# Moving the first splits of u and down tiles, the next phase's weight splits, and one block's normalisation

## The chip, the cores and the metric

One core of a Trainium2 chip. The metric is the device time of one execution in microseconds (us). Engines: PE is TensorE (matmuls; PEld its weight loads), DVE is VectorE, ACT is ScalarE, POOL is GpSimd, SP is SyncE, which here only starts DMAs.

## The reference: what is computed

```python
# attention: q, k, v (4, 8, 576, 64), s (4, 8, 576)
scores = q @ k^T / 8 ; cum = cumsum(max(s, 0))
scores = where(causal, -1e9, scores + min(-(cum_i - cum_j), 0))
attn = exp(scores - rowmax) / (rowsum + 1e-9)
x = (attn @ v) laid out as (2304 tokens, 512)
# two MLPs, one after the other; the first normalises its rows
xn = x / sqrt(mean(x*x) + 1e-6) * rms_g
y = (silu(xn @ w_gate) * (xn @ w_val)) @ w_out      # d_ff = 1536
out = (silu(y @ w2_gate) * (y @ w2_val)) @ w2_out
```

All of it is float32. The kernel keeps that precision by splitting each operand into a high and a low part of the matmul's faster format: ACT copies the high part, DVE or POOL subtracts it from the source for the low part, and PE makes three matmuls (high by high, high by low, low by high) for each product.

## The kernel before

**Blocks and phases.** The 2304 tokens are cut into four blocks of 384, 384, 768 and 768. A block passes through the two MLPs in two phases, so there are phases 0 to 7: phases 0 to 3 for the two small blocks, phases 4 and 5 for the third block, 6 and 7 for the fourth. Each phase has a gate part (12 steps j over d_ff in pieces of 128) and a down part (12 steps f over the same pieces). In phases 4 to 7 a gate step ("cycle") is seven products P1 to P7 of a Winograd form of the 2x2 block product, 6 matmuls each, 42 in a cycle. It works on sums and differences of blocks of the input (B11, B12, B21, B22 and T1 to T4, each split into high and low: `split_hi` on ACT, `split_lo` on DVE, the differences by `make_t` on DVE) and of the weights (S1 to S4, made by POOL).

**Order.** One list, `order`, is made by a planner and walked by all engines; each does the parts that fall to it, in the order of the list, with semaphores between them. Attention (16 pairs of heads, `attention_order`) is woven (`weave`) into phases 0 to 3 so that PE alternates between the two; the last attention element stands between the down steps 0 and 1 of phase 3. `SQ` of pair 4n+3 ends the row sums of squares of the n-th of the four sequences. The third block needs sequences 1 and 2, so its sums are ready after pair 11; its normalisation stands after pair 15.

**Names in the list.** `WA` splits A11, A12 and S2 of one weight step (ACT high, DVE low) and lets POOL make S2, S3, S4 and the sum that becomes S1 (lines 955 to 962); `WB` splits S3, S4, S1 and A22 (ACT high L1381, POOL low L968). `WO` splits one tile of the down weights (ACT L1242, POOL L881) and `US` one row tile of u, the result of a gate step (ACT L1253, DVE L996); in the down part `D` with f does both for f + 2. `R` sums squares over partitions (PE L1551) and takes the square root (ACT L1316), `RV` the reciprocal (DVE L1075), `XN` multiplies one quarter of one half of the block (DVE L1117), `XW` and `Y` split the input blocks of a first and of a second MLP. `P1` to `P7` also name the work on a product: ACT copies P1, P6 and P7 out of PSUM (L1388, L1397, L1404), DVE adds (L1171, L1181, L1191), ACT takes Tanh (L1410, L1416), DVE multiplies (L1196, L1201, L1204, L1214). `DL` finishes one accumulator of the down part. In the PE rows L1608 are the seven products, L1456 the down matmuls, L1568 the gate and value matmuls of the small blocks.

**Where the touched pieces stand before.** In each gate part of phases 4 to 7 the first two `WO` and `US` stand in cycles 5 and 6. The next phase's `WA` steps 0 and 1 stand in cycles 10 and 11, its `WB` step 0 in cycle 11 and `WB` step 1 behind down step 0. The third block's `R`, `RV`, `XN` and the first splits stand in the down part of phase 3; its last input splits (`XW` 4 to 6) stand among the first products of phase 4, as in phase 6. The last split of phases 5 and 7 (B22) stands ahead of cycle 0.

**Rings.** Transposed probabilities, transposed q and k and the outputs of attention go through two PSUM banks in turn (`RING`; a bank is free when DVE has counted `ring_done`). Raw weights come by DMA into a ring of three tiles, of four from phase 4 on; SP starts the next load into a tile when the splits that read it are done, and waits for that in the order of the list. The split down tiles and u tiles have rings of three.

## Time and profile before

| | us |
|---|---|
| median of 3 runs (1163.79 to 1166.65) | 1164.44 |
| the profiled execution | 1162.97 |
| its span in the trace | 1160.9 |
| PE busy | 1079.3 (93%) |
| DVE busy | 808.0 (70%) |
| POOL busy | 732.1 (63%) |
| ACT busy | 643.4 (55%) |

The span runs from the first to the last instruction; the execution's own time is 2.1 us longer. Matmuls are pipelined and their ends are modelled. "Idle before" in a row is the time for which that engine did nothing ahead of it, and the name behind the arrow is who ended it. Positions in the trace: phase 3 ends at about 581 us, gate parts of phases 4 to 7 begin at about 581, 726, 871 and 1014, their down parts at 676, 819, 964 and 1106.

### The profile page before, as it was taken

What the parts mean: (1) busy time and instruction counts of PE and PEld (TensorE: products, weight loads), DVE (VectorE), ACT (ScalarE), POOL (GpSimd) and SP (SyncE); (2) the same over time, 40 slices, a digit from 0 to 9 for tenths busy, and PEclk for the clock granted to TensorE, in tenths of its full rate; (3) what the DMA queues carried; (4) which work ended last, traced back from release to release, by engine and by line L of the source; (5) the groups of instructions that cost most, each with busy time, mean ns of one, the idle gap of its engine ahead of it and who ended that gap; (6) DMA issues with size and microseconds to landing.
All of it is one profiled execution on the core that took longest, in us unless ns stands there. A gap on an engine that the chain in (4) does not pass through costs nothing.

```text
span 1160.9 us, 19619 instructions
## 1 busy us (share of the span) xinstructions
PE 1079.3 (93%) x6180; PEld 990.3 (85%) x6180; DVE 808.0 (70%) x1512; ACT 643.4 (55%) x1391; POOL 732.1 (63%) x774
## 2 busy tenths in 40 slices
PE   5876999999899999998699999999999999999998
PEld 4655999997699888986489999999789999999986
DVE  6877557546676776667868863889776895478842
ACT  5775556646466666665356543665445654355533
POOL 3664768567466786677568873488644886358721
PEclk9986999999999999999799999999999999999999
DMA  6633455444344644322312331023221233111211
GB/s 172 154 93 80 122 140 154 111 132 124 116 128 131 155 121 127 114 83 74 97 57 73 91 92 55 19 73 92 91 90 39 72 92 91 55 38 57 90 37 55
DMA packets 184069, 109.96 MB, mean 95 GB/s; under 512 B 64864, under 2 KB 163168, under 8 KB 183968
## 3 DMA queue, kind: packets, MB, share of 16 engines
q1 hardware_dynamic: 181536, 108.12, 32.8%
q8 instruction: 51, 0.84, 0.3%
q10 hardware_dynamic: 2432, 0.59, 0.2%
q14 instruction: 50, 0.41, 0.1%
HBM read 103.88 MB, written 4.79 MB: 94 GB/s over the span
## 4 chain that ended last, share of the span: by engine, by line
PE 34%; issue 7%; DVE 5%; POOL 5%; ACT 3%; DMA 0%; DVEq 0%; ACTq 0%; POOLq 0%; SPq 0%
PE psum L1456 18%; PE psum L1608 16%; POOL s L955 1%; POOL s L960 1%; ACT a_sp L1381 1%; POOL raw L958 1%; DVE a_sp L1162 1%; POOL a_sp L968 1%; DVE th L1201 1%; DVE u_raw L1204 1%; ACT a_sp L1373 0%; DVE sq_sum L1075 0%; DVE x_t L1019 0%; DMA out<-u_gate_val 0%; ACT th L1410 0%
## 5 line engine op out<-in xcount | busy, mean ns | idle before, releaser
L1608 PE MATMUL psum<-b_sp,a_sp 128*128 128x384 f32 x2016 | 356.0, 335 | 18.0 <-ACT p L1388 15.1
L1608 PEld LDWEIGHTS psum<-b_sp,a_sp 128*128 128x128 f32 x2016 | 348.6, 188 | 25.0 <-issue 19.3
L1568 PE MATMUL psum<-xs,gv_sp 128*128 128x384 f32 x1152 | 238.1, 348 | 0.0
L881 POOL TENSOR_TENSOR wo_sp<-raw,wo_sp 128x512 fp32r<-128x512 f32 x96 | 137.6, 1435 | 122.7 <-ACT wo_sp L1242 122.7
L996 DVE TENSOR_TENSOR u_sp<-u_raw,u_sp 128x384 fp32r<-128x384 f32 (+1 forms) x96 | 134.1, 1399 | 102.6 <-ACT u_sp L1253 101.8
L1568 PEld LDWEIGHTS psum<-xs,gv_sp 128*128 128x128 f32 x1152 | 193.9, 188 | 8.1 <-issue 4.6
L1456 PE MATMUL psum<-wo_sp,u_sp 128*128 128x512 f32 x648 | 161.9, 409 | 16.3 <-DVE u_sp L996 15.4
L1456 PEld LDWEIGHTS psum<-wo_sp,u_sp 128*128 128x128 f32 x648 | 124.4, 194 | 50.9 <-DVE u_sp L996 19.8
L874 POOL TENSOR_TENSOR gv_sp<-raw,gv_sp 128x1024 fp32r<-128x1024 f32 x48 | 115.2, 2399 | 71.7 <-ACT gv_sp L1235 70.6
L1456 PE MATMUL psum<-u_sp,wo_sp 128*128 128x384 f32 x864 | 159.0, 340 | 1.1 <-POOL wo_sp L881 0.8
L1456 PEld LDWEIGHTS psum<-u_sp,wo_sp 128*128 128x128 f32 x864 | 148.2, 188 | 3.4 <-issue 2.6
L1242 ACT ACTIVATE wo_sp<-raw 128x512 fp32r<-128x512 f32 x96 | 60.0, 625 | 99.4 <-PE psum L1456 94.4
L1033 DVE TENSOR_TENSOR pt_lo<-psum,pt_hi 128x384 fp32r<-128x384 f32 (+3 forms) x160 | 77.3, 483 | 45.4 <-ACT pt_hi L1291 45.1
L968 POOL TENSOR_TENSOR a_sp<-s,a_sp 128x512 fp32r<-128x512 f32 x48 | 66.5, 1386 | 59.0 <-ACT a_sp L1381 59.0
L915 POOL TENSOR_SCALAR probs<-probs,rden 128x576 f32<-128x576 f32 (+2 forms) x144 | 79.7, 565 | 33.1 <-DVE rden L1070 32.7
L1291 ACT ACTIVATE pt_hi<-psum 128x384 fp32r<-128x384 f32 (+3 forms) x160 | 68.7, 435 | 48.4 <-PE psum L1513 47.9
L1307 ACT ACTIVATE probs<-probs,neg_max 128x576 f32<-128x576 f32 (+2 forms) x144 | 82.9, 582 | 10.9 <-DVE neg_max L1061 10.8
L1513 PE MATMUL psum<-ident,probs 128*128 128x128 f32 x400 | 73.6, 287 | 14.9 <-DVE pt_lo L1033 7.5
L1513 PEld LDWEIGHTS psum<-ident,probs 128*128 128x128 f32 x400 | 52.1, 147 | 26.4 <-issue 23.3
L1410 ACT ACTIVATE th<-gate 128x384 f32<-128x384 f32 x48 | 25.2, 526 | 88.9 <-DVE gate L1171 88.8
L955 POOL TENSOR_TENSOR s<-raw 128x256 f32<-128x256 f32 x48 | 43.4, 905 | 46.0 <-DVE a_sp L1162 46.0
L1061 DVE CUSTOM_DVE_ANT_0 probs<-psum,cum_bc 128x512 f32<-128x512 f32 (+3 forms) x128 | 57.4, 485 | 20.2 <-POOL cum_bc L900 12.2
(111 smaller groups left out, 1715.9 us busy)
## 6 DMA issues: line engine op xcount, KB each, us to landing
raw<-in_moe_w_gate SPq DMA_DIRECT2D x96, 256.0 KB, 3.1
raw<-in_moe_w_val SPq DMA_DIRECT2D x96, 256.0 KB, 3.4
raw<-in_moe_w_out SPq DMA_DIRECT2D x96, 256.0 KB, 3.0
cum_bc<-cum_scratch SPq DMA_DIRECT2D x32, 288.0 KB, 4.4
cum_tail<-cum_scratch SPq DMA_DIRECT2D x32, 144.0 KB, 3.8
v_raw<-in_v SPq DMA_DIRECT2D x32, 128.0 KB, 2.4
q_raw<-in_q SPq DMA_DIRECT2D x30, 128.0 KB, 2.5
k_raw<-in_k SPq DMA_DIRECT2D x30, 128.0 KB, 2.5
```

What stands on the lines that cost most here:

```text
L874: nc.gpsimd.tensor_tensor(gv_sp[n % GV_RING][:, LO, :, :, :].rearrange(flat), raw_tiles("gv", n), gv_sp[n % GV_RING][:, HI, :, :, :].rearr ...
L881: nc.gpsimd.tensor_tensor(wo_sp[n % WO_RING][:, LO, :], raw_tiles("wo", n), wo_sp[n % WO_RING][:, HI, :].bitcast(FP32), ALU.subtract).then ...
L915: nc.gpsimd.tensor_scalar(x, x, rden[slot][:, hh:hh + 1], 1.0, ALU.mult, ALU.mult).then_inc(norm_done, 1)
L968: nc.gpsimd.tensor_tensor(a_blocks(n, LO, first, last), src, a_blocks(n, HI, first, last).bitcast(FP32), ALU.subtract).then_inc(wb_lo_done, 1)
L996: nc.vector.tensor_tensor(us[:, LO, :], u_raw(ph)[:, f, :], us[:, HI, :].bitcast(FP32), ALU.subtract).then_inc(u_lo_done, 1)
L1033: nc.vector.tensor_tensor(lo, src, hi.bitcast(FP32), ALU.subtract).then_inc(ring_done, 1)
L1291: nc.scalar.activation(hi, src, ACT.Copy).then_inc(ring_hi, 1)
L1307: nc.scalar.activation(x, x, ACT.Exp, bias=neg_max[slot][:, col:col + 1], scale=-1.0, accum_out=den[slot][:, hh:hh + 1]).then_inc(exp_done, 1)
L1456: mm = nc.tensor.matmul(o, lhs, rhs, start=start and (w, x) == PASSES[0], stop=stop and (w, x) == PASSES[-1])
L1513: mm = nc.tensor.transpose(psum[:, bank, x * P:(x + 1) * P], probs[slot][:, o + kb * P:o + kb * P + P], ident[:, :])
L1568: mm = nc.tensor.matmul(psum[:, bank, 0:W], w_sp[:, w, int(g), kt, :], x_sp[:, x, kt, c * W:(c + 1) * W], start=kt == 0 and (w, x) == PASS ...
L1608: mm = nc.tensor.matmul(psum[:, bank, 0:W], a_sp[n % GV_RING][:, w, A_PLACE[a_name], kt, :], b_sp[:, x, B_PLACE[b_name], kt, :], start=fre ...
```

## The change

- `WO`/`US` 0 go from cycle 5 to cycle 10, `WO`/`US` 1 from cycle 6 to cycle 11.
- `WA` is cut in two list elements (`WA`: A11, A12 and POOL's four sums; `WS`: the split of S2). The next phase's `WA`, `WS`, `WB` for steps 0 and 1 all stand behind down steps 0 to 5, one a step.
- The third block is normalised during attention of pairs 13 to 15. A new ring element `R2` (PE sum, ACT square root, DVE reciprocal of the first half of the columns) stands 27 attention elements behind `SQ` of pair 11, once for each half; then come, 9 elements apart, `RV2` twice (reciprocal of the other columns) and `XN` eight times.
- All input splits `XW` (0 to 7) of phases 4 and 6 stand in the down part ahead, with a finer plan; in phases 5 and 7 the split of B22 goes to a new `Y` 7 behind the value add (`C2`) of cycle 0.
- At `RV` ACT runs a Tanh of one column (`table_col`).
- The load of the first raw tile of phase 4 into the fourth place moves ahead with its wait for the end of attention, to down step 0 of phase 3.

```diff
     def prep_order(t):
...
-        xw = [("XW", t, n, 0) for n in range(4)]
-        plan = [[("R", t, 0, 0), ("R", t, 1, 0)], [("RV", t, 0, 0)], [("RV", t, 1, 0)], xn[0:3], xn[3:6], xn[6:8] + xw[0:1]]
-        plan += [[x] for x in xw[1:]]
-        if t == STAGE1:
-            for n, x in enumerate((("WA", 0), ("WB", 0), ("WA", 1))):
-                plan[2 * n + 1].append((x[0], t * MLPS, x[1], 0))
-        return plan
+        xw = [[("XW", t, n, 0)] for n in range(8)]
+        if t == STAGE1:
+            weights = [[(x, t * MLPS, n, 0)] for x, n in (("WA", 0), ("WS", 0), ("WB", 0), ("WA", 1), ("WS", 1))]
+            return [[], xw[0], xw[1] + weights[0], xw[2] + weights[1], xw[3], xw[4] + weights[2], xw[5], xw[6], xw[7]] + weights[3:]
+        return [[("R", t, 0, 0), ("R", t, 1, 0)], [("RV", t, 0, 0)], [("RV", t, 1, 0)], xn[:4], xn[4:]] + xw
...
     def step_order(ph):
...
-            else:
-                yield "XW", phases[ph][0], int(x[1]), 0
...
             yield "C2", ph, j, 0
-            if j + 2 < FT or not last:
-                yield ("WA",) + next_step(ph, j + 2) + (0,)
+            if j == 0 and phases[ph][1]:
+                yield "Y", ph, 7, 0
+            if j + 2 < FT:
+                yield "WA", ph, j + 2, 0
+                yield "WS", ph, j + 2, 0
+            elif j + 2 == FT:
+                yield "WO", ph, 0, 0
+                yield "US", ph, 0, 0
             if more:
                 yield "P6", ph, j + 1, 0
-            if j and (more or not last):
-                yield ("WB",) + next_step(ph, j + 1) + (0,)
-            if j in (5, 6):
-                yield "WO", ph, j - 5, 0
-                yield "US", ph, j - 5, 0
+            if j and more:
+                yield "WB", ph, j + 1, 0
             yield "P4", ph, j, 0
             if more:
                 yield "P2", ph, j + 1, 0
+            else:
+                yield "WO", ph, 1, 0
+                yield "US", ph, 1, 0
             yield "P3", ph, j, 0
...
     def phase_order(ph):
...
-            if f == 0 and winograd(ph) and ph + 1 < PHASES:
-                yield "WB", ph + 1, 1, 0
+            if f < 6 and winograd(ph) and ph + 1 < PHASES:
+                yield ("WA", "WS", "WB")[f % 3], ph + 1, f // 3, 0
...
+        if t + 1 == STAGE1:
+            at = now.index(("SQ", 3 * BATCH_PAIRS - 1, 0, 0)) + 1
+            norm = [("RV2", STAGE1, h, 1) for h in range(2)] + [("XN", STAGE1, h, c) for h, c in HALF_ROWS]
+            at += 3 * NORM_APART
+            now[at:at] = [("R2", STAGE1, h, 0) for h in range(2)]
+            for x in norm:
+                at += NORM_APART
+                now.insert(at, x)
...
-                elif kind == "R" and (a, b) == (STAGE1, 0):
+                elif kind == "d" and (a, b) == (STAGE1 * MLPS - 1, 0):
                     sp.wait_ge(ring_done, RINGS)
                     load_raw(raw_first4)
...
+                elif kind == "R2":
+                    dve.wait_ge(ring_hi, ring_use[kind, a, b, c] + 1)
+                    x = tok_cols(sq_sum, a, b)[:, 0:W // 2]
+                    nc.vector.reciprocal(x, x).then_inc(ring_done, 1)
+                elif kind == "RV2":
+                    x = tok_cols(sq_sum, a, b)[:, c * (W // 2):(c + 1) * (W // 2)]
+                    nc.vector.reciprocal(x, x).then_inc(rinv2_done, 1)
...
+                elif kind == "RV" and b == BLOCK_HALVES[a] - 1:
+                    nc.scalar.activation(table_col[:, :], eps_col[:, :], ACT.Tanh)
+                elif kind == "R2":
+                    n = ring_use[kind, a, b, c]
+                    act.wait_ge(ring_ready, n + 1)
+                    nc.scalar.activation(tok_cols(sq_sum, a, b), psum[:, ring_bank[n], 0:W], ACT.Sqrt, bias=eps_col[:, :], scale=1.0 / DM
+                                         ).then_inc(ring_hi, 1)
...
+                elif kind == "R2":
+                    pe.wait_ge(sq_added, 3 * BATCH_PAIRS)
+                    apart(pe)
+                    nc.tensor.matmul(psum[:, bank, 0:W], ones[:, :], tok_cols(sq_sum, a, b), start=True, stop=True).then_inc(ring_ready, 1)
```

## Rows read from the trace of the kernel before

**Rows 1.** The page's list of busy times: us, share of the span, instructions.

```profile
PE 1079.3 (93%) x6180; PEld 990.3 (85%) x6180; DVE 808.0 (70%) x1512; ACT 643.4 (55%) x1391; POOL 732.1 (63%) x774
```

**Rows 2.** Windows: stretch, length, busy us by engine, granted clock, DMA share, GB/s.

```profile
480.00:500.00 20.00, 20.00 (x135) 18.79 (x134) 14.49 (x40) 13.54 (x34) 13.37 (x16) 1.00 0.34 94
539.20:581.40 42.20, 29.28 (x96) 21.07 (x95) 34.12 (x33) 18.24 (x33) 25.12 (x20) 0.80 0.29 85
757.30:764.50 7.20, 7.20 (x43) 7.20 (x43) 6.28 (x10) 4.28 (x10) 6.06 (x7) 1.00 0.24 74
778.60:787.70 9.10, 7.57 (x43) 7.28 (x43) 8.63 (x11) 5.38 (x12) 8.16 (x8) 1.00 0.20 59
```

**Rows 3.** Timeline of PE, end of phase 3 and start of phase 4.

```profile
541.73 6.76 PE L1456 MATMUL psum<-wo_sp,u_sp 128*128 128x512 f32 x27
...
575.36 6.17 PE L1456 MATMUL psum<-wo_sp,u_sp 128*128 128x512 f32 x18 [4.04 <-DVE u_sp L996]
581.37 6.40 PE L1608 MATMUL psum<-b_sp,a_sp 128*128 128x384 f32 x36
589.40 7.95 PE L1608 MATMUL psum<-b_sp,a_sp 128*128 128x384 f32 x42 [1.63 <-ACT p L1388]
```

**Rows 4.** Timeline of PE in phases 4 to 7: matmuls run on until an idle time.

```profile
635.33 7.52 PE L1608 MATMUL psum<-b_sp,a_sp 128*128 128x384 f32 x42 [1.14 <-ACT p L1388]
...
675.19 1.34 PE L1608 MATMUL psum<-b_sp,a_sp 128*128 128x384 f32 x6 [0.87 <-DVE u_gate_val L1181]
...
828.80 42.45 PE L1456 MATMUL psum<-wo_sp,u_sp 128*128 128x512 f32 x180
...
1021.51 43.92 PE L1608 MATMUL psum<-b_sp,a_sp 128*128 128x384 f32 x252 [0.88 <-ACT p L1388]
...
1075.48 29.38 PE L1608 MATMUL psum<-b_sp,a_sp 128*128 128x384 f32 x168 [1.56 <-ACT p L1388]
1105.09 1.33 PE L1608 MATMUL psum<-b_sp,a_sp 128*128 128x384 f32 x6 [0.23 <-DVE u_gate_val L1181]
```

**Rows 5.** Timeline of DVE in two cycles of phase 5, without and with the u split.

```profile
763.98 1.24 DVE L1162 TENSOR_TENSOR a_sp<-raw,a_sp 128x512 fp32r<-128x512 f32 x1
...
783.15 1.97 DVE L996 TENSOR_TENSOR u_sp<-u_raw,u_sp 128x768 fp32r<-128x768 f32 x1
```

**Rows 6.** Group: POOL's split of down tiles, 539 to 582 us; busy, mean ns, idle before.

```profile
L881 POOL TENSOR_TENSOR wo_sp<-raw,wo_sp 128x512 fp32r<-128x512 f32 x8 | 12.4, 1561 | 7.7 <-ACT wo_sp L1242 7.7
```

**Rows 7.** The page's DMA issues: count, KB each, us from issue to landing.

```profile
raw<-in_moe_w_val SPq DMA_DIRECT2D x96, 256.0 KB, 3.4
```

**Rows 8.** Timeline of ACT at the start of phases 5 and 6.

```profile
732.32 0.79 ACT L1266 ACTIVATE b_sp<-psum 128x768 fp32r<-128x768 f32 x1
733.01 0.48 ACT L1388 ACTIVATE p<-psum 128x384 f32<-128x384 f32 x1
...
876.19 1.28 ACT L1410 ACT_TABLE_LOAD   x1 [0.47 <-DVE gate L1171]
877.48 0.52 ACT L1410 ACTIVATE th<-gate 128x384 f32<-128x384 f32 x1
```

**Rows 9.** Groups of DVE instructions in the same stretch, same columns.

```profile
L1117 DVE SCALAR_TENSOR_TENSOR x_t<-x_t,g_col,sq_sum 128x384 f32<-128x384 f32 x8 | 9.0, 1167 | 0.0
L1019 DVE TENSOR_TENSOR x_t<-x_t 128x768 f32<-128x768 f32 x4 | 5.9, 1489 | 0.0
L1075 DVE RECIPROCAL sq_sum<-sq_sum 128x384 f32<-128x384 f32 x2 | 5.1, 2538 | 0.0
L1004 DVE TENSOR_TENSOR b_sp<-x_t,b_sp 128x768 fp32r<-128x768 f32 x5 | 4.6, 945 | 0.0
```

**Rows 10.** Timeline of POOL: its last work for attention.

```profile
541.72 1.42 POOL L933 TENSOR_TENSOR sq_sum<-sq_sum,sq 128x576 f32<-128x576 f32 x1 [0.20 <-POOL sq L929]
```

**Rows 11.** One line each: the multiply (ns min/median/max) and the partition sum.

```profile
L1117 DVE SCALAR_TENSOR_TENSOR x_t<-x_t,g_col,sq_sum x16: 604/606/1642, 553.4 to 849.5; 128x384 f32<-128x384 f32 x16
L1551 PE MATMUL psum<-sq_sum,ones x12: 483/486/979, 97.6 to 828.8; 128*128 128x384 f32 x12
```

More of the change, by code:

```diff
@@ L63, in attention_moe_program @@
     HALF_ROWS = ((0, 0), (0, 1), (1, 0), (1, 1), (1, 2), (1, 3), (0, 2), (0, 3))
-    SPLITS = (("B11", "B22", "T1", "T2", "B21", "T3", "T4"), ("B11", "T1", "T2", "B21", "T3", "T4", "B22"))
+    SPLITS = (("B11", "B22", "T1", "B21", "T2", "T3", "T4"), ("B11", "T1", "T2", "B21", "T3", "T4", "B22"))
     MADE = (("T1", "T3", "T2", "T4"), ("T1", "T2", "T3", "T4"))
@@ L240, in weave @@
         return got
-    RING = ("T", "Q", "PV0", "PV1")
+    RING = ("T", "Q", "PV0", "PV1", "R2")
+    NORM_APART = 9
     att = list(attention_order())
@@ L687, in first_use @@
                     eng.wait_ge(blocks_done, split_before(ph, name))
-            elif not winograd(before) and bank >= 4:
+            elif not winograd(before) and bank >= mlp_banks(before):
                 eng.wait_ge(z_done, 2 * UNITS)
                 eng.wait_ge(ring_done, RINGS)
-            elif bank in (rms_bank(phases[ph][0], 0), rms_bank(phases[ph][0], 1)):
+            elif not winograd(before) and bank >= accs(before):
+                eng.wait_ge(u_done, q0[ph])
+            elif winograd(before) and bank in (rms_bank(phases[ph][0], 0), rms_bank(phases[ph][0], 1)):
                 eng.wait_ge(rms_done, rms0[phases[ph][0]] + 2)
@@ L1156, in _ @@
                         split_lo(a, "T4")
+                    elif b == 7:
                         split_lo(a, "B22")
-                elif kind == "WA":
-                    n = step2(a, b)
-                    for x, (src, first, last) in enumerate(wa_blocks(n)):
-                        dve.wait_ge(wa_hi_done, 2 * n + x + 1)
-                        nc.vector.tensor_tensor(a_blocks(n, LO, first, last), src, a_blocks(n, HI, first, last).bitcast(FP32),
-                                                ALU.subtract).then_inc(wa_lo_done, 1)
+                elif kind in ("WA", "WS"):
+                    n, x = step2(a, b), int(kind == "WS")
+                    src, first, last = wa_blocks(n)[x]
+                    dve.wait_ge(wa_hi_done, 2 * n + x + 1)
+                    nc.vector.tensor_tensor(a_blocks(n, LO, first, last), src, a_blocks(n, HI, first, last).bitcast(FP32),
+                                            ALU.subtract).then_inc(wa_lo_done, 1)
                 elif kind == "P2":
@@ L1260, in split_hi @@
                     if name[0] == "B":
-                        act.wait_ge(xn_done, (rms0[phases[ph][0]] + 2) * KT)
+                        act.wait_ge(xn_done, (BLOCK_FIRST[phases[ph][0]] + 2) * KT)
                     else:
@@ L1348, in _ @@
                             act.wait_ge(ring_done, RINGS)
-                    for name in {0: ("B11",), 1: ("B22",), 2: ("T1",), 3: ("T2", "B21"), 4: ("T3",), 5: ("T4",)}.get(b, ()):
+                    for name in {0: ("B11",), 1: ("B22",), 2: ("T1",), 3: ("B21",), 4: ("T2",), 5: ("T3",), 6: ("T4",)}.get(b, ()):
                         split_hi(ph, name)
@@ L1358, in _ @@
                         nc.scalar.activation(x_block(phases[a][0], "B12"), y_block(a - 1, "B12"), ACT.Copy).then_inc(b12_taken, 1)
-                    for name in {0: ("B11",), 1: ("T1",), 2: ("T2",), 3: ("B21",), 4: ("T3",), 5: ("T4",), 6: ("B22",)}[b]:
+                    for name in {0: ("B11",), 1: ("T1",), 2: ("T2",), 3: ("B21",), 4: ("T3",), 5: ("T4",), 7: ("B22",)}.get(b, ()):
                         split_hi(a, name)
-                elif kind == "WA":
-                    n = step2(a, b)
-                    for x, (src, first, last) in enumerate(wa_blocks(n)):
-                        if x == 0:
-                            raw_here("gv", a * FT + b)
-                            if n == 0:
-                                act.wait_ge(ring_done, RINGS)
-                            if n >= GV_RING:
-                                act.wait_ge(p_ready["P2"], n - GV_RING + 1)
-                        else:
-                            act.wait_ge(s_made, 4 * n + 3)
-                        apart(act)
-                        nc.scalar.activation(a_blocks(n, HI, first, last), src, ACT.Copy).then_inc(wa_hi_done, 1)
+                elif kind in ("WA", "WS"):
+                    n, x = step2(a, b), int(kind == "WS")
+                    src, first, last = wa_blocks(n)[x]
+                    if x == 0:
+                        raw_here("gv", a * FT + b)
+                        if n == 0:
+                            act.wait_ge(ring_done, RINGS)
+                        if n >= GV_RING:
+                            act.wait_ge(p_ready["P2"], n - GV_RING + 1)
+                    else:
+                        act.wait_ge(s_made, 4 * n + 3)
+                    apart(act)
+                    nc.scalar.activation(a_blocks(n, HI, first, last), src, ACT.Copy).then_inc(wa_hi_done, 1)
                 elif kind == "WB":
```

28 lines of the change are left out of this document (16 added, 12 removed).

## The prediction

> **What bounds the kernel now.** I read the page first: PE is busy 93% of the span, DVE 70%, POOL 63% [rows 1]. So a change can gain only where PE stands still or is slowed, at most 81.6 us in all. Next I read the windows. In the attention stretch PE has no idle time though DVE is busy 14.5 of 20 us [rows 2]. From 539.2 to 581.4 it is otherwise: PE 29.3 of 42.2 us at a granted clock of 0.80, DVE 34.1 [rows 2]. The reader is to see the two kinds of loss there: idle and slow clock. PE's own timeline then shows where it waits. At the end of phase 3 the down matmuls come in runs with idle times ended by DVE's split of u, the last of them 4.04 us [rows 3]. In phases 4 to 7 PE runs on and stops at four kinds of place [rows 3, 4]: once early in cycle 0 (1.63 us in phase 4, 0.88 in phase 7; with 1.03 and 0.88 between), twice where the splits of cycles 5 and 6 stand (first 1.14, last 1.56; eight places, together 10.5 us), once ahead of the last P3 (0.87, in phase 7 only 0.23), and nowhere in the down parts.
>
> **Part 1, the first splits of u and down tiles.** A cycle without them takes 7.2 us with PE busy throughout and DVE busy 6.28 us, POOL 6.06; cycle 6 of phase 5 takes 9.1 us with DVE at 8.63, POOL at 8.16 [rows 2]. The added u split takes 1.97 us there [rows 5], more than DVE's 0.9 us of room. In cycle 10 the u split takes the place of a weight split of 1.24 us [rows 5] and a smaller one, and POOL makes one tile split in place of four sums; in cycle 11 there are no weight splits at all. DVE's sum in cycle 10 is at most 6.28 - 1.24 + 1.97 = 7.0 us, under 7.2, and the smaller split goes from it too. I cost the new places at nothing, the cover being PE's 42 matmuls; without it they cost what they cost now. All eight idle times go: **-10.5**. Bounds: 0 (they move along) and -10.5. The idle time ahead of the last P3 hangs on DVE's u row of the cycle before; phase 7, which has no next weights in cycles 10 and 11, shows 0.23 against 0.87 [rows 4]. The others become like it in part, since they keep a u split: I take half of 3 x 0.64, **-1.0** (bounds 0 and -1.9).
>
> **Part 2, the next weights in the down part.** Six `WA`/`WS`/`WB` elements go behind down steps 0 to 5. A down step of the large blocks is 18 matmuls of 42.45/180 = 0.236 us [rows 4], 4.2 us (24 shorter ones in the other MLP, about the same). DVE adds at most 1.24 us a step to a u split of 1.97 [rows 5], POOL four sums or two splits to a tile split of 1.56 [rows 6]. By the cycle, POOL's four sums and two splits are all its 6.06 us [rows 2], so a step gets at most about 3.7 more and comes to 5.3 us in two steps of six; the next is 1.6, and the tile ring is two steps ahead. Nothing: **0** (bounds 0 and 2 x 1.1 us for each of three down parts, 6.6). SP waits at each `WB` in its order; behind it stand only raw loads needed 3 or 4 steps later, and a load lands in 3.4 us [rows 7].
>
> **Part 3, the start of the gate parts.** P6 of step 1 waits for ACT's copy of P1. ACT does Tanh, then the split of B22 (0.79 us), then the copy; in phase 6 a table load of 1.28 us ahead of Tanh [rows 8]. With B22's split behind the value add the copy starts at 732.32 for 733.01: -0.7 in phases 5 and 7. In phase 6 the load goes to `RV` in the down part, where ACT idles: 1.28 us covers the 1.03, all of it goes. In phase 4 the load (the square root stands before it) and two splits leave the queue: the 1.63 [rows 3] go. Together **-4.1** (bounds -2, if B22's split now delays P3, and -4.4).
>
> **Part 4, the down part of phase 3.** The last u split on DVE ends about 0.2 us before the run of 18 at 575.36 [rows 3]; DVE works nearly without a break, so count its work ahead of that point. Away: two reciprocals (5.1) and eight multiplies (9.0) [rows 9], 14.1. Away too: the second weight step's splits, about 1.3, and the start is 2.5 us earlier, since PE's sums (539.2 to 541.7, the start of the first run [rows 3]) and the square roots no longer stand in front of the next tile and u splits. Added ahead of it: four block splits of 0.945 (T1, B21, T2, T3) and one difference of 1.49 [rows 9], 5.3. So 575.2 - 14.1 - 1.3 - 2.5 + 5.3 = 562.6, and the 18 last matmuls at 0.236 instead of 6.17 us [rows 3, 4] end at 566.8. Phase 4 starts there and not at 581.4: **-14.6**. Check by the others: PE alone needs 90 matmuls (27, 18, 18, 9, 18), 539.3 + 90 x 0.236 = 560.5; POOL is free of attention at 543.1 [rows 10], then has eight tile splits (12.4 [rows 6]) and, by a cycle's 6.06, one weight step's sums and splits: 561.6 for the last tile, about DVE's time. Three engines lie within 2 us of each other, so the sum cannot be better than -20.9. Its other end: POOL keeps all 7.7 us of waits for ACT [rows 6]: 543.1 + 12.4 + 6.1 + 7.7 + 4.2 = 573.5, -7.9. I take DVE's, since the waits are for down reads, which come earlier.
>
> **Part 5, what attention pays.** PE: two sums of two 0.48 us matmuls [rows 11], about 0.85 each: +1.7, no longer hidden by anything, since PE is full there. ACT: square root and back, two loads of 1.28, hidden like the rest of ACT's 13.5 of 20 us [rows 2]. DVE: four half reciprocals (5.1 together by [rows 9]) and eight multiplies, each between 0.60 and 1.64 us [rows 11], mean 1.17 under POOL's load [rows 9]: 14.1 us spread over some 65 us (two pairs of 30 us), which takes DVE from 14.5 to about 18.8 of 20 us at worst. Behind each stand the copies that free the two ring banks, and PE waits for these. Nothing in the trace shows this stretch so full; the bounds are 0 and all 14.1. PE has no idle time at 14.5, so most is covered; between the ends I take 2.5. The ring itself: sum 0.85, load 1.28, root 0.58, half reciprocal 1.27, 4 us until the first bank is free, while PE has two list elements of about 1.1 us each, a score product and an output product in front: no more than 1 us, inside the 2.5. The profile has an activation 0.01 us behind the end of its table load [rows 8]. The Trainium skill (ScalarE: Activation LUTs, What ACT_TABLE_LOAD costs) puts about 1.38 us of drain on top of the 1.28; by the page the first bank would be free 1.4 us later, and the sum up to 1.4 us worse; this trace does not show that drain. The part: **+4.2**, between +1.7 and +15.8.
>
> **The sum.** -10.5 - 1.0 + 0 - 4.1 - 14.6 + 4.2 = -26.0. Against the profiled execution's 1162.97 that is 1137.0; it lies 1.5 below the median of the runs shown, so the forecast is 1138.5, say **1138**.
>
> **Rivals.**
> A. The tile chain keeps its waits in phase 3's down part: -7.9 for -14.6, 1145. For it: POOL's work there is as long as DVE's. Against: the waits are ended by ACT, which loses the waits for the rows.
> B. Attention pays in full: +15.8 for +4.2, 1150. For it: DVE would be at 94%, in order, ahead of a ring of two; the multiply took up to 1.64 us when POOL worked. Against: no idle time at 72%. The Trainium skill (SBUF — State Buffer, Who interferes with whom) says that a DVE instruction with two SBUF inputs contends with a GpSimd instruction that reads SBUF; the spread of 0.60 to 1.64 us agrees, and by the page both engines would pay here.
> C. The cycles' idle times come again in cycles 10 and 11: 1149. For it: the same two splits by the same engines. Against: DVE's 7.0 us or less for 7.2.
> D. Slower than before: the raw ring. Down parts now mix two kinds of loads in four tiles, and SP waits for `WB` in order. The tile for down steps 8 and 9 goes into the place that `WB` 0 frees, some 15 us into the part (three steps and its splits), and is needed at 25: 10 - 3.4 [rows 7] leaves 6.6 us. Four down parts would each have to lose over 6.5 us for the gain of 26 to be gone, so `WB` 0 would have to end over 13 us late. 1170 in that case. Against it: the DMA engines are busy 24% in a cycle [rows 2].
> E. All engines fit in phase 3's down part as PE alone would, -20.9: 1132.
>
> **How the numbers follow.** Forecast 0.58 (its own range 1134 to 1143), A 0.13, B 0.12, C 0.08, E 0.04, D 0.03, and 0.02 for several of A, B and C together with the down parts' 6.6, which end near no change. A measurement here tells about 0.3% (3.5 us) from no change; all but D and the last are faster by more. Faster 0.95, same 0.02, slower 0.03. The range reaches to E's 1132 and to 1149, between A and B, which leaves out D, the mixture and most of B.
>
> **What would show it.** Phase 4's first product at about 567 + 4 = 571 in the new trace; no PE idle over 0.3 us in cycles 6 and 7; P6 of step 1 without a wait in phases 4 and 6; PE idle of 1 to 4 us more between 460 and 540; no PE idle in the down parts of phases 4 to 6; clock at full in 540 to 580. A table load next to the partition sums at about 461, and none at the start of phases 4 and 6. The prediction is wrong if attention stretches by over 8 us, or if the down part of phase 3 still takes over 35 us from the last attention output.

## The result, and the profile after

The changed kernel takes **1155.13 us** (median of 5 runs, 1151.81 to 1157.01), the kernel before beside it 1165.15 (5 runs, 1163.79 to 1166.7): a ratio of 0.9909, with a 95% interval of 0.9888 to 0.9929. The gain is 10 us where 26 were forecast, and 1155 lies outside the range of 1132 to 1149. The profiled execution took 1155.13 us as well, 7.8 less than the 1162.97 of the one before.

For every kernel I cut the span at the same three places of PE's own work: the first output product of pair 7 (at 270.6 us before, 271.8 after; ahead of it nothing is changed, and it comes 262.0 to 265.4 us after PE's first matmul in all kernels of the study, with no relation to their edits); the down matmul right behind the last attention output (538.43 and 551.24 us in the rows of the two kernels); and phase 4's first product (581.37 [rows 3] and 588.83). The three stretches are called attention, phase 3's down part, and the rest; the rest ends with PE's last matmul.

| us | attention | phase 3's down part | the rest |
|---|---|---|---|
| before | 267.9 | 42.9 | 575.5 |
| after | 279.4 | 37.6 | 560.4 |
| measured | +11.6 | -5.4 | -15.0 |
| forecast | +4.2 | -14.6 | -15.6 |

Together -8.8, and with 1.2 more ahead of pair 7 it is -7.6, the difference of the two spans (1160.9 and 1153.3).

Each stretch is read from one execution. The changed kernel and five others below whose list has the same order in attention have 278.1 to 279.8 us there; the kernel before and the two with its order have 266.9 to 267.9. So a difference of up to 1.7 us between two kernels' attention is not resolved by one pair of readings.

The page of the changed kernel, the line that answers [rows 1]:

```profile
PE 1084.1 (94%) x6180; PEld 996.5 (86%) x6180; DVE 797.2 (69%) x1514; ACT 651.4 (56%) x1396; POOL 736.4 (64%) x774
```

Windows of the changed kernel, columns as in [rows 2]: 20 us of attention, and phase 3's down part.

```profile
480.00:500.00 20.00, 19.64 (x124) 17.70 (x125) 15.11 (x39) 11.35 (x26) 11.72 (x18) 1.00 0.42 124
551.24:588.83 37.59, 26.93 (x96) 20.27 (x95) 30.36 (x25) 17.87 (x32) 26.69 (x20) 0.86 0.35 105
```

Timeline of PE in the changed kernel, from the end of phase 3 on. It answers [rows 3] and [rows 4].

```profile
551.24 5.04 PE L1489 MATMUL psum<-wo_sp,u_sp 128*128 128x512 f32 x21
557.71 4.36 PE L1489 MATMUL psum<-wo_sp,u_sp 128*128 128x512 f32 x18 [1.43 <-POOL wo_sp L893]
566.58 8.01 PE L1489 MATMUL psum<-wo_sp,u_sp 128*128 128x512 f32 x27 [4.51 <-POOL wo_sp L893]
576.97 3.66 PE L1489 MATMUL psum<-wo_sp,u_sp 128*128 128x512 f32 x9 [2.38 <-POOL wo_sp L893]
582.98 6.00 PE L1489 MATMUL psum<-wo_sp,u_sp 128*128 128x512 f32 x18 [2.35 <-DVE u_sp L1008]
588.83 6.41 PE L1645 MATMUL psum<-b_sp,a_sp 128*128 128x384 f32 x36
595.97 5.44 PE L1645 MATMUL psum<-b_sp,a_sp 128*128 128x384 f32 x30 [0.73 <-ACT p L1421]
...
604.10 73.15 PE L1645 MATMUL psum<-b_sp,a_sp 128*128 128x384 f32 x420 [0.20 <-ACT p L1421]
677.41 1.34 PE L1645 MATMUL psum<-b_sp,a_sp 128*128 128x384 f32 x6 [0.17 <-DVE u_gate_val L1206]
736.09 80.39 PE L1645 MATMUL psum<-b_sp,a_sp 128*128 128x384 f32 x462 [0.16 <-ACT p L1421]
...
862.15 8.71 PE L1489 MATMUL psum<-wo_sp,u_sp 128*128 128x512 f32 x36 [0.48 <-DVE u_sp L1008]
873.31 84.57 PE L1645 MATMUL psum<-b_sp,a_sp 128*128 128x384 f32 x486 [0.37 <-issue]
```

The reader sees two things. In the gate parts PE no longer stops in cycles 5 and 6: a run of 420, 462 or 486 matmuls goes up to the last P3, and the wait there is 0.17 where it was 0.87 [rows 4]. In phase 3's down part there are still four long waits and a slow clock, but three of them are now ended by POOL's tile split, where all (2.20, 2.52, 2.85 and 4.04 us) were ended by DVE's split of u [rows 3].

### The profile page after: what moved, and what is told of

Same layout as the page of the kernel before. It is cut to its first block, busy times and chain, and to the rows that moved or that the text cites. A ratio compares the mean times of both kernels' runs of the same rounds, so it can differ in the third digit from the quotient of the medians.

```text
span 1153.3 us, 19627 instructions
## 1 busy us (share of the span) xinstructions
PE 1084.1 (94%) x6180; PEld 996.5 (86%) x6180; DVE 797.2 (69%) x1514; ACT 651.4 (56%) x1396; POOL 736.4 (64%) x774
## 4 chain that ended last, share of the span: by engine, by line
PE 44%; DVE 5%; issue 2%; ACT 1%; POOL 1%; DMA 0%; ACTq 0%; DVEq 0%; SPq 0%; POOLq 0%
PE psum L1645 29%; PE psum L1489 15%; DVE u_sp L1008 1%; DVE x_t L1140 1%; DVE b_sp L1016 1%; DVE a_sp L1187 0%; DVE x_t L1031 0%; DVE sq_sum L1087 0%; DMA out<-u_gate_val 0%; ACT wo_sp L1267 0%; DVE u_gate_val L1216 0%; ACT u_sp L1278 0%; PE psum L1566 0%; POOL s L967 0%; ACT th L1449 0%
## 5 line engine op out<-in xcount | busy, mean ns | idle before, releaser
L893 POOL TENSOR_TENSOR wo_sp<-raw,wo_sp 128x512 fp32r<-128x512 f32 x96 | 135.2, 1412 | 103.7 <-ACT wo_sp L1267 103.7
L1008 DVE TENSOR_TENSOR u_sp<-u_raw,u_sp 128x384 fp32r<-128x384 f32 (+1 forms) x96 | 128.9, 1345 | 83.2 <-ACT u_sp L1278 82.4
L1489 PE MATMUL psum<-u_sp,wo_sp 128*128 128x384 f32 x864 | 162.1, 343 | 0.5 <-DVE u_raw L1117 0.3
L1489 PEld LDWEIGHTS psum<-u_sp,wo_sp 128*128 128x128 f32 x864 | 151.0, 189 | 3.2 <-issue 1.4
L967 POOL TENSOR_TENSOR s<-raw 128x256 f32<-128x256 f32 x48 | 51.8, 1079 | 46.2 <-DVE a_sp L1187 46.2
L1278 ACT ACTIVATE u_sp<-u_raw 128x384 fp32r<-128x384 f32 (+1 forms) x96 | 64.4, 671 | 0.0
```

The costliest lines, as they stand in the source:

```text
L893: nc.gpsimd.tensor_tensor(wo_sp[n % WO_RING][:, LO, :], raw_tiles("wo", n), wo_sp[n % WO_RING][:, HI, :].bitcast(FP32), ALU.subtract).then ...
L1008: nc.vector.tensor_tensor(us[:, LO, :], u_raw(ph)[:, f, :], us[:, HI, :].bitcast(FP32), ALU.subtract).then_inc(u_lo_done, 1)
L1489: mm = nc.tensor.matmul(o, lhs, rhs, start=start and (w, x) == PASSES[0], stop=stop and (w, x) == PASSES[-1])
```

## The experiments

All were made from the changed kernel; each ratio is to the kernel before in the same series, and the table at the end has all of them.

**The normalisation goes back into the down part**, the rest of the change stays.

```diff
-            return [[], xw[0], xw[1] + weights[0], xw[2] + weights[1], xw[3], xw[4] + weights[2], xw[5], xw[6], xw[7]] + weights[3:]
+            return [[("R", t, 0, 0), ("R", t, 1, 0)], [("RV", t, 0, 0)] + weights[0], [("RV", t, 1, 0)] + weights[1], xn[0:3],
+                    xn[3:6] + weights[2], xn[6:8] + xw[0], xw[1], xw[2], xw[3], xw[4] + weights[3], xw[5] + weights[4]] + xw[6:]
...
-        if t + 1 == STAGE1:
+        if False:
...
```

> The changed kernel with the third block's sums, roots, reciprocals and multiplies back in the down part of phase 3; all else of the change stays. The step from the last attention output to the first product of phase 4 took 42.9 us before the change and 37.6 after it, and attention up to that output ends 12.8 us later after it. Theory 1 (what is gained in the down part is less than what attention pays): faster than the changed kernel by 4 to 9 us, about 1149, with the last attention output within 2 us of the kernel before and 40 to 45 us from there to phase 4. Theory 2 (the sum of the prediction: the down part gives 14.6 and attention pays 4.2): slower than the changed kernel by about 10, 1165. Theory 3 (attention is late for another reason than the normalisation, such as the changed plan of phase 3): attention still ends over 6 us later than before.

Measured: 1146.54 us, ratio 0.985 (0.9828 to 0.9873). Attention 266.9, down part 40.1, the rest 560.5. The first theory's time, attention and down part all came out. So moving the normalisation is a loss: it costs attention 12.5 us and gives the down part 2.5. Of the kernels that leave nothing out this is the fastest, by 8.6 us over the changed one; its interval overlaps that of the next, the kernel with a cheap `R2` below.

**What attention pays for.** Four edits. First, the planner no longer counts 700 ns for each `R2`:

```diff
-        return {"Q": 436, "PV0": 916, "PV1": 860, "R2": 700}.get(kind, 10)
+        return {"Q": 436, "PV0": 916, "PV1": 860}.get(kind, 10)
```

> The changed kernel with R2 counted at 10 instead of 700 in the planner's costs, nothing else. In the changed kernel PE has idle times of 2.13, 0.89 and 1.49 us up to 60 us ahead of the first R2, which the kernel before and the one with the normalisation put back don't have, and a stretch of low clock. Theory 1 (the two costs of 700 shift how all of phases 2 and 3 are woven): those idle times go, and attention ends 3 to 6 us earlier than in the changed kernel. Theory 2 (what R2 does itself sets it): within 1.5 us of the changed kernel.

Measured: 1148.47 us, 0.9872 (0.9853 to 0.9891), attention 272.4, which is 7.0 less and more than the 3 to 6 expected, the other stretches as they were. Nothing of the computation is different, only where the weave puts MLP work between attention's: the two lists part in phase 2, some 200 elements ahead of the first `R2`. Timeline of PE in the changed kernel, 81 and 18 us ahead of the first `R2` (at 465.0 us):

```profile
383.62 0.41 PE L1546 MATMUL psum<-ident,probs 128*128 128x128 f32 x2 [2.13 <-DVE pt_lo L1045]
...
446.65 0.41 PE L1546 MATMUL psum<-ident,probs 128*128 128x128 f32 x2 [1.49 <-DVE pt_lo L1045]
...
447.71 2.17 PE L1489 MATMUL psum<-u_sp,wo_sp 128*128 128x384 f32 x6
...
451.66 1.31 PE L1605 MATMUL psum<-xs,gv_sp 128*128 128x384 f32 x6
```

In both places transposes wait for DVE's split (`pt_lo`) of the ones before. Behind the second wait, six matmuls of 384 columns take 2.17 us where 1.31 is usual: the granted clock is 0.72 over the 6 us from 446 to 452, which is 3.4 us at the lower of the two levels. In the cheap-cost kernel neither wait is there; the two longest between 320 us and `R2` are 0.87 and 0.74. The waits come with the order, the low clock does not always: `splits back`, `weights back` and `short tile splits` have the same order and the same two waits, and a granted clock of 1.00 behind both.

Second, the two `R2` stand next to each other, so that no Tanh comes between the square roots; third, the root is a copy (the root is left out), so that no table is loaded:

```diff
-                if ring and now[0][0] in RING and late < 1500 and n < end:
+                pair = now[0][0] == "R2" and got[-1][0] == "R2"
+                if ring and now[0][0] in RING and late < 1500 and n < end and not pair:
```

> The changed kernel with the two R2 elements next to each other in the list, so that no Tanh of the gate comes between their two square roots: two table loads for four. Theory 1 (two extra loads of 1.28 us hold ACT, then DVE behind it, then the ring): 2 to 4 us faster than the changed kernel, and the pair of heads around R2 about 3 us shorter. Theory 2 (the price is DVE's added work of 14 us, the loads are hidden): within 1 us of the changed kernel, or slower, since both ring banks are now held at once.

```diff
-                    nc.scalar.activation(tok_cols(sq_sum, a, b), psum[:, ring_bank[n], 0:W], ACT.Sqrt, bias=eps_col[:, :], scale=1.0 / DM
+                    nc.scalar.activation(tok_cols(sq_sum, a, b), psum[:, ring_bank[n], 0:W], ACT.Copy
```

> The changed kernel with a Copy in place of the square root in R2: no table load at all in attention; the root is left out. Theory 1 (table loads): 4 to 6 us faster than the changed kernel, nearly all around R2. Theory 2 (DVE's added work): within 1.5 us of it. What stays of the 12.8 us by which attention ends later is then the price of the DVE work, the PE sums and the changed weave.

Measured: adjacent 1153.10 us, 0.9895 (0.9872 to 0.9918), attention 278.0 (-1.4); copy 1154.01 us, 0.991 (0.9888 to 0.9932), attention 275.6 (-3.8). The medians of the whole (1155.13 for the changed kernel) are too near to each other to tell the theories apart; the stretch says that four loads cost 3.8, a little less than the 4 to 6 of the first theory. What the copy takes away is seen in ACT's timeline of the changed kernel:

```profile
465.48 1.28 ACT L1349 ACT_TABLE_LOAD   x1
466.77 0.58 ACT L1349 ACTIVATE sq_sum<-psum,eps_col 128x384 f32<-128x384 f32 x1
467.37 1.28 ACT L1455 ACT_TABLE_LOAD   x1
468.67 0.49 ACT L1455 ACTIVATE th<-psum 128x384 f32<-128x384 f32 x1
469.17 1.28 ACT L1349 ACT_TABLE_LOAD   x1
470.47 0.58 ACT L1349 ACTIVATE sq_sum<-psum,eps_col 128x384 f32<-128x384 f32 x1
471.07 1.28 ACT L1332 ACT_TABLE_LOAD   x1
```

A Tanh stands between the roots, so there are four loads and not two. DVE waits for each root, and PE for the transpose behind the second reciprocal. The same stretch on DVE and on PE:

```profile
467.39 1.35 DVE L1126 RECIPROCAL sq_sum<-sq_sum 128x192 f32<-128x192 f32 x1 [1.74 <-ACT sq_sum L1349]
471.08 1.35 DVE L1126 RECIPROCAL sq_sum<-sq_sum 128x192 f32<-128x192 f32 x1 [2.34 <-ACT sq_sum L1349]
```

```profile
472.58 0.63 PE L1546 MATMUL psum<-ident,probs 128*128 128x128 f32 x4 [1.39 <-DVE sq_sum L1126]
```

Each root starts 0.01 to 0.02 us behind the end of its load. The Trainium skill (ScalarE: Activation LUTs, What ACT_TABLE_LOAD costs) puts about 1.38 us of drain on top of the 1.28; by these rows no such time lies behind a load.

The same two edits on top of the cheap cost:

> The changed kernel with both: R2 counted at 10 in the planner, and the two R2 next to each other. From a fixed point in phase 1 to the last attention output the kernels so far took 267.9 (before), 279.4 (changed), 272.4 (cost 10), 278.0 (adjacent), 266.9 us (normalisation back). If the weave and the two extra table loads are causes of their own, it takes 270 to 272 and the whole is 1146 to 1149, no better than the kernel with the normalisation back in the down part (1146.5). If they are one cause, it stays at 272.4 and 1148.5 or more.

> The changed kernel with R2 counted at 10 and a Copy in place of its square root, which is left out: no table load. If the weave, the table loads and the two sums on PE (1.7 us) are the whole price of attention, that stretch takes 268 to 270 us (266.9 + 1.7 for the sums, and up to 1.5 for what DVE adds). If a further cost of the reciprocals and multiplies on DVE is hidden in it, 271 or more.

Measured: adjacent 1149.10 us, 0.9882 (0.9862 to 0.9902), attention 272.8; copy 1147.75 us, 0.9857 (0.9838 to 0.9876), attention 270.7. ACT's timeline of the cheap-cost kernel, without the adjacent edit, says how to read them:

```profile
463.12 1.28 ACT L1349 ACT_TABLE_LOAD   x1
464.42 1.05 ACT L1349 ACTIVATE sq_sum<-psum,eps_col 128x384 f32<-128x384 f32 x2
465.49 1.28 ACT L1332 ACT_TABLE_LOAD   x1
```

With the cheap cost there are two loads already: the list has a `U` between the two `R2`, and no `g`, which holds the Tanh. So the adjacent edit had no load to save there (272.8 against 272.4), and the expected text's "two extra table loads" are themselves a product of the cost of 700. The copy then takes away two loads and gives 1.7, at the limit of what is resolved, where it took away four and gave 3.8 in the changed kernel. Compared with loads alike, the weave alone costs 4.9 us (copy, 275.6 against 270.7) or 5.2 (adjacent, 278.0 against 272.8).

What is left over the kernel before can be read from windows of the whole attention stretch, the kernel before, the changed one, and the one with cheap cost and copy:

```profile
270.58:538.43 267.85, 255.61 (x1585) 228.19 (x1585) 186.37 (x447) 165.05 (x389) 180.02 (x205) 1.00 0.43 120
271.83:551.24 279.41, 260.04 (x1589) 230.63 (x1589) 197.25 (x459) 171.67 (x396) 182.59 (x204) 0.99 0.41 115
270.71:541.41 270.70, 257.21 (x1589) 229.09 (x1589) 197.78 (x459) 166.66 (x392) 182.51 (x204) 1.00 0.42 119
```

PE's busy time is 1.6 us more in the last than in the first, with the four matmuls of the two sums; its idle time is 13.5 for 12.2. In the changed kernel it is 19.4.

Fourth, the third block's multiplies work on 8 columns of 384 (the rest of them is left out):

```diff
...
+                    if a == STAGE1:
+                        x, r = x[:, 0:8], r[:, 0:8]
...
```

> The changed kernel with the eight multiplies of the third block's rows over 8 columns instead of 384: that part of the computation is left out. Theory 1 (DVE's added work holds the copies that free the ring): attention ends 2 to 5 us earlier than in the changed kernel, idle times of PE behind pair 12 go. Theory 2 (the multiplies are hidden, the reciprocals and loads are what costs): within 1 us.

Measured: 1155.91 us, 0.9933 (0.9912 to 0.9955), attention 278.8, 0.6 less, DVE 14.4 of 20 us in 480 to 500 for 15.1, as by the second theory. That DVE's added work makes attention longer is not borne out. It is a weak test of that, though: the eight multiplies still took 5.0 us together for 7.4 (more on this below), and the reciprocals stayed whole.

**Phase 3's down part.** POOL's splits of phase 3's down tiles 4 to 11, the eight of this stretch, work on 16 columns of 512 (the rest of the low parts is left out):

```diff
+                few = slice(0, 16) if 3 * FT + 4 <= n < 4 * FT else slice(0, DM)
...
```

> The changed kernel with POOL's low part of the down tiles 4 to 11 of phase 3 over 16 columns instead of 512: that part of the computation is left out. POOL is busy 26.7 of 37.6 us there, DVE 30.4. Theory 1 (the two engines get in each other's way over what they read, so that their times add): the stretch falls to 26 to 31 us, and the block splits of DVE, 1.56 us in the mean now, fall to about 1.0 to 1.2. Theory 2 (only the order in POOL's queue): the stretch falls by 4 to 7 us, DVE's durations stay. Theory 3 (DVE alone sets it): 36 us or more.

Measured: 1145.59 us, 0.9848 (0.9825 to 0.987). Attention 278.3, down part 29.9, the rest 560.5. The stretch and the block splits are where the first theory had them. Only POOL's work was taken away (its busy time fell from 26.7 to 17.9 us), but DVE's own splits became shorter as well (30.4 to 22.0). Groups of DVE in the down part, first the changed kernel (551.24 to 588.83 us), then this one (548.87 to 578.72); the first answers [rows 9]:

```profile
L1016 DVE TENSOR_TENSOR b_sp<-x_t,b_sp 128x768 fp32r<-128x768 f32 x7 | 10.9, 1558 | 0.0
L1008 DVE TENSOR_TENSOR u_sp<-u_raw,u_sp 128x384 fp32r<-128x384 f32 x8 | 9.2, 1153 | 3.3 <-ACT u_sp L1278 3.3
L1031 DVE TENSOR_TENSOR x_t<-x_t 128x768 f32<-128x768 f32 x4 | 6.5, 1624 | 0.0
```

```profile
L1009 DVE TENSOR_TENSOR u_sp<-u_raw,u_sp 128x384 fp32r<-128x384 f32 x8 | 7.8, 980 | 3.3 <-ACT u_sp L1279 3.3
L1017 DVE TENSOR_TENSOR b_sp<-x_t,b_sp 128x768 fp32r<-128x768 f32 x7 | 7.8, 1109 | 0.0
```

Before, the same block split took 0.945 us [rows 9]. Four of those five stood where POOL was idle; at the fifth DVE began 0.06 us ahead of a tile split, and POOL's instruction was the long one (2.04 us). Now the mean is 1.56, and 1.11 with short tile splits beside it. The Trainium skill (SBUF — State Buffer, Who interferes with whom) says that the two engines share a pair of ports and that one holds it at a time; the three means agree.

The weights of phase 4 all go behind the block splits:

```diff
-            return [[], xw[0], xw[1] + weights[0], xw[2] + weights[1], xw[3], xw[4] + weights[2], xw[5], xw[6], xw[7]] + weights[3:]
+            return [[]] + xw[0:7] + [xw[7] + weights[0], weights[1], weights[2], weights[3], weights[4]]
```

> The changed kernel with the WA, WS and WB elements of phase 3's down part at its end (behind step 9 and the accumulators) instead of at steps 3, 4 and 6. Theory 1 (POOL's four sums and two splits stand in front of tile splits for which PE waits, 4.5 and 2.4 us): 37.6 us from the last attention output to phase 4 becomes 31 to 34, with 1 to 3 us given back in the first cycles: 2 to 5 us faster than the changed kernel. Theory 2 (DVE's own work sets the stretch, as in the prediction): 36 to 38 us and as much or more given back, so same or slower.

Measured: 1156.98 us, 0.9936 (0.991 to 0.9963). The down part is 5.4 us shorter (32.2), as the first theory had it, but the rest is 5.5 longer (565.9) and not 1 to 3: phase 4 starts sooner and then waits for its weights (1.31 for POOL's `a_sp`, 2.49 and 0.73 more). The work has no free place there; it only changes who waits.

Last, in the kernel with the normalisation back, its reciprocals and multiplies work on 8 columns (the rest of them is left out; the line is that of the multiplies above, with one like it for the reciprocals):

> The third block's normalisation stands in phase 3's down part again, but its two reciprocals and eight multiplies work on 8 columns in place of 384, so that their work (about 12.6 us of DVE in norm_back's down part: 5.1 for the reciprocals, 7.5 for the multiplies) is left out. In norm_back the stretch from the last attention output to phase 4's first product takes 40.1 us. Theory 1 (DVE's work counts one for one, as the prediction had it): the stretch falls to 27 to 29 us. Theory 2 (POOL, and the splits that DVE and POOL slow for each other, come next): it falls to 34 to 38 us, no better than the 37.6 us of the changed kernel, and PE then waits for down tiles from POOL. The attention stretch stays as in norm_back (267 us) and the phases 4 to 7 as well (560.5 us). Time by theory 1 about 1135, by theory 2 1141 to 1145 us.

Measured: 1141.53 us, 0.9814 (0.9791 to 0.9837), down part 35.4. The length is in the second theory's interval, but its premise and the first's were off: DVE's busy time fell from 32.8 to 27.3, by 5.5 and not by 12.6, and the stretch by 4.7. Per microsecond of work really taken off DVE 0.85 came back, which speaks for the first. The multiplies hardly became shorter, as DVE's timeline of this kernel shows, with POOL's below it:

```profile
549.69 3.72 DVE L1140 SCALAR_TENSOR_TENSOR x_t<-x_t,g_col,sq_sum 128x8 f32<-128x8 f32 x3
...
556.82 0.35 DVE L1140 SCALAR_TENSOR_TENSOR x_t<-x_t,g_col,sq_sum 128x8 f32<-128x8 f32 x2
```

```profile
547.90 4.25 POOL L893 TENSOR_TENSOR wo_sp<-raw,wo_sp 128x512 fp32r<-128x512 f32 x3
...
554.98 1.29 POOL L893 TENSOR_TENSOR wo_sp<-raw,wo_sp 128x512 fp32r<-128x512 f32 x1
558.83 1.29 POOL L893 TENSOR_TENSOR wo_sp<-raw,wo_sp 128x512 fp32r<-128x512 f32 x1 [2.56 <-ACT wo_sp L1267]
```

Beside POOL's splits three multiplies of 8 columns take 1.24 us each; from 556.3 to 558.8 POOL stands, and two take 0.18 each. Beside a split of 1.3 to 1.4 us a multiply takes about as long as POOL's instruction, though it has only 8 columns to do.

**The gate parts.** In one kernel the u and tile splits go back to cycles 5 and 6; in another they stay at the end and the next phase's weights go back into cycles 10 and 11:

```diff
-            elif j + 2 == FT:
-                yield "WO", ph, 0, 0
-                yield "US", ph, 0, 0
...
+            if j in (5, 6):
+                yield "WO", ph, j - 5, 0
+                yield "US", ph, j - 5, 0
...
-            else:
-                yield "WO", ph, 1, 0
-                yield "US", ph, 1, 0
```

> The changed kernel with the first two splits of u and down tiles back in cycles 5 and 6; the next weights stay in the down part. Theory 1 (the cycles' idle times are DVE's room of 0.9 us against a u split of 1.97): the eight idle times come back, together 9 to 11 us, so 1165. Theory 2 (they came of both kinds of splits together, by POOL or the order of loads): 0 to 4 us come back.

```diff
-            if j + 2 < FT:
+            if j + 2 < FT or not last:
-                yield "WA", ph, j + 2, 0
-                yield "WS", ph, j + 2, 0
+                yield ("WA",) + next_step(ph, j + 2) + (0,)
+                yield ("WS",) + next_step(ph, j + 2) + (0,)
...
-            if j and more:
-                yield "WB", ph, j + 1, 0
+            if j and (more or not last):
+                yield ("WB",) + next_step(ph, j + 1) + (0,)
...
-            if f < 6 and winograd(ph) and ph + 1 < PHASES:
-                yield ("WA", "WS", "WB")[f % 3], ph + 1, f // 3, 0
+            if f == 0 and winograd(ph) and ph + 1 < PHASES:
+                yield "WB", ph + 1, 1, 0
```

> The changed kernel with the next phase's weight splits back in cycles 10 and 11 (and one behind down step 0), the first u and down tile splits staying in cycles 10 and 11. Theory 1 (moving the weights is what makes room for the u splits: DVE 6.28 + 1.97 us for a cycle of 7.2): 1 to 1.5 us of idle time come back in each of cycles 10 and 11, 6 to 9 us in three phases, none in the last. Theory 2 (there was room at the end of the gate part anyway): 0 to 3 us.

Measured: the splits back, 1170.68 us, 1.0053 (1.0032 to 1.0074), the rest 574.7, 14.3 more; the weights back, 1163.45 us, 0.9995 (0.9981 to 1.0009), the rest 567.8, 7.4 more. PE's timeline of the one, in phase 4, then of the other:

```profile
641.78 7.52 PE L1642 MATMUL psum<-b_sp,a_sp 128*128 128x384 f32 x42 [1.16 <-ACT p L1418]
651.11 29.40 PE L1642 MATMUL psum<-b_sp,a_sp 128*128 128x384 f32 x168 [1.80 <-ACT p L1418]
```

```profile
673.91 3.62 PE L1650 MATMUL psum<-b_sp,a_sp 128*128 128x384 f32 x18 [1.37 <-POOL a_sp L985]
678.42 1.32 PE L1650 MATMUL psum<-b_sp,a_sp 128*128 128x384 f32 x6 [0.89 <-DVE u_gate_val L1211]
```

With the splits in the middle all eight waits are back (0.97 to 1.80, 10.8 together), and PE's busy time in the gate parts is 3.5 us more, 1.6 of it a stretch at low clock in phase 7; that makes 14.3, more than the 9 to 11 expected. With the weights back but the splits at the end, three phases wait 1.37 and 0.9 in cycles 10 and 11, as the first theory had it in size; the 1.37 is ended by POOL's split of weights, the 0.9 is the wait that stood there before (0.87 [rows 4]). Both halves of the change are needed: the end of the gate part holds the splits without a wait only if the next weights are out of it. That is rival C's waits in cycles 10 and 11, and they would have come had the weights stayed.

| kernel | us | ratio (95%) | attention | down, ph. 3 | rest |
|---|---|---|---|---|---|
| changed | 1155.13 | 0.9909 (0.9888-0.9929) | 279.4 | 37.6 | 560.4 |
| normalisation back | 1146.54 | 0.985 (0.9828-0.9873) | 266.9 | 40.1 | 560.5 |
| the same, 8 columns | 1141.53 | 0.9814 (0.9791-0.9837) | 267.4 | 35.4 | 561.0 |
| cheap `R2` | 1148.47 | 0.9872 (0.9853-0.9891) | 272.4 | 37.6 | 560.4 |
| cheap, adjacent | 1149.10 | 0.9882 (0.9862-0.9902) | 272.8 | 37.6 | 560.3 |
| cheap, copy | 1147.75 | 0.9857 (0.9838-0.9876) | 270.7 | 37.6 | 560.6 |
| adjacent | 1153.10 | 0.9895 (0.9872-0.9918) | 278.0 | 39.0 | 560.3 |
| copy | 1154.01 | 0.991 (0.9888-0.9932) | 275.6 | 38.4 | 560.6 |
| multiplies 8 columns | 1155.91 | 0.9933 (0.9912-0.9955) | 278.8 | 38.7 | 560.4 |
| short tile splits | 1145.59 | 0.9848 (0.9825-0.987) | 278.3 | 29.9 | 560.5 |
| weights of ph. 4 late | 1156.98 | 0.9936 (0.991-0.9963) | 279.8 | 32.2 | 565.9 |
| splits back | 1170.68 | 1.0053 (1.0032-1.0074) | 278.1 | 37.4 | 574.7 |
| weights back | 1163.45 | 0.9995 (0.9981-1.0009) | 278.1 | 38.7 | 567.8 |

## Why the prediction was wrong, and where it held

**Part 1's mechanism held; that Parts 1 to 3 together did is partly luck.** Forecast -10.5, -1.0, 0 and -4.1, together -15.6; measured -15.0 in the rest. That is -18.3 in the four gate parts and +3.3 in the down parts of phases 4 to 7, two misses that cancel. In the gate parts all eight waits are gone (10.5). Ahead of the last P3 the wait went to about 0.2 in all phases, 2.1 together where I took half of that. The early waits fell by 2.8 and not by 4.1: phase 4's is 0.73 and not gone (1.63 before [rows 3]); phases 5, 6 and 7 have 0.16, 0.37 and 0.18. Another 2.9 us is PE's busy time, which the forecast left out: before, the 42 matmuls between two waits took 7.52 [rows 4], and 42 of a run of 462 take 7.31. In the down parts, which Part 2 put at 0 with a bound of 6.6, phases 4 and 6 are 0.96 longer each, phase 5 1.16 with one new wait of 0.48, phase 7 0.2. Windows of phase 4's down part, before and changed, show it with PE busy throughout:

```profile
676.37:726.29 49.92, 49.92 (x290) 49.92 (x289) 22.41 (x19) 18.28 (x28) 24.02 (x18) 1.00 0.26 74
678.59:729.47 50.88, 50.88 (x290) 50.88 (x289) 24.57 (x22) 21.21 (x33) 32.81 (x26) 1.00 0.27 84
```

This part is longer with the splits back (0.95) and with the weights back (1.4) as well; the cause is open. Rival C did not happen, and the runs say why.

**Part 4 failed: forecast -14.6, measured -5.4, outside its bounds of -7.9 and -20.9.** The count of instructions was right: ahead of the last u split stand six block splits and four makes, as I had it. Their price was wrong. I took the block split's mean from places where POOL was idle or came second; now POOL is already at work when four of the six begin. In DVE's rows up to the last u split the six block splits take 9.4 us for 5.7 by the forecast's price, the eight u splits 9.2 for 7.6, the one weight step 2.7 for 1.3, the four makes 6.5 for 6.0: 7.3 us more. The last u split ends 31.6 us behind the last attention output; the forecast had 24.2 (562.6 less 538.4). The 18 matmuls behind it took 6.0 us at a low clock and not 4.2. These two, 7.4 and 1.8, are the 9.2 that Part 4 missed. So the step that failed is DVE's prices, taken from one stretch and used in another. A second weakness is the order: I added up DVE alone and took POOL and ACT as having time, and in fact each waits on the other in turn. What that costs by itself is not shown, since DVE's dearer rows alone make 7.3 of the 7.4. ACT's timeline, then POOL's, in the changed kernel:

```profile
571.22 0.85 ACT L1291 ACTIVATE b_sp<-x_t 128x768 fp32r<-128x768 f32 x1 [4.99 <-DVE x_t L1031]
...
573.01 0.62 ACT L1267 ACTIVATE wo_sp<-raw 128x512 fp32r<-128x512 f32 x1
```

```profile
572.76 1.30 POOL L980 TENSOR_TENSOR a_sp<-s,a_sp 128x512 fp32r<-128x512 f32 x1 [3.34 <-ACT a_sp L1414]
...
575.26 3.52 POOL L893 TENSOR_TENSOR wo_sp<-raw,wo_sp 128x512 fp32r<-128x512 f32 x2
```

ACT stands 5 us for DVE's make, with the high parts of the weights and of the next tile queued behind; POOL then splits that tile only at 575.3, and PE waits 2.38 at 576.97. That PE goes on waiting for tiles is what rival A said, with 9.2 us where A had 6.7 of loss; A did not have DVE's prices. `short tile splits` takes 8.8 us from POOL and, through it, 8.4 from DVE, and the stretch loses 7.7; the two cannot be told apart by it. The 8 columns with the normalisation back take 5.5 from DVE and the stretch loses 4.7.

**Part 5 failed: forecast +4.2, measured +11.6.** Its bounds held, its likeliest value did not, and the loss is not where I looked. Of the 11.6: 4.9 is the weave, which a cost of 700 for two elements shifts from phase 2 on (the two copy kernels, no loads in either); 3.8 the four table loads (changed against copy), of which the weave's order brings two, by a Tanh between the roots; 2.9 is left, of which 1.6 is PE's own added work, the two sums, for the 1.7 of the forecast. The prediction had no term for the planner's cost, counted two loads, and took them as hidden. It also read "no idle time" from 20 us [rows 2]; over the whole stretch PE was idle 12.2 of 267.9 us before, so attention was not covered everywhere. DVE's multiplies, the worry of rival B, moved attention by 0.6, less than is resolved. So attention went more than halfway to B's +15.8, by another way than B's.

Of the time that the forecast was off in the span (26.0 against 7.6), Part 4 holds 9.2, Part 5 7.4, Parts 1 to 3 0.6, and 1.2 lies ahead of pair 7.

Both signs that the prediction named as its refutation are there: attention is longer by more than 8 us (11.6), and the down part takes more than 35 (37.6).

**What stays open.** Why the weave with the cost makes those waits was read from rows, not tried element by element. The 1.3 us left of attention's part has no experiment of its own; the four half reciprocals on DVE, 5.4 us, were left out in none. Nor has the 3.3 us that the down parts of phases 4 to 7 grew. Whether a cheap cost, another order of ACT in the down part and the normalisation in attention could beat 1146.5 wasn't tried; the best version measured is the one with the normalisation back, 1.9 us ahead of the cheap `R2`, which their intervals do not separate.

## What to carry to other kernels

A duration read from a stretch is only good for a place where the neighbour engine does the same as there: a DVE split of two SBUF tiles cost 0.95 or 1.56 us here by what POOL did beside it. When work is moved into a stretch that a planner lays out, its cost entry is part of the change: compare the order with and without it before counting instructions. A sum that comes out can hide two misses: cut it where the forecast cuts it. Take apart a change of several moves; here the others alone gain 18 us (1146.54 against 1164.57 beside it), and the third gives 8.6 of them back.
